# Third ReLU product block ahead of the output blocks, and three buffers placed anew

**Profile.** One profiled execution on the slowest core, in us unless ns is written; L12 is line 12 of the kernel. 1 busy time (PEld: TensorE's weight loads), 2 busy tenths in 40 slices (PEclk: granted clock), 3 DMA queues, 4 the chain that ended last, 5 costly groups with the idle time before them and its releaser, 6 DMA issues.

```text
span 275.7 us, 4496 instructions
## 1 busy us (share of the span) xinstructions
PE 268.2 (97%) x1574; PEld 211.3 (77%) x1574; DVE 185.7 (67%) x457; ACT 158.7 (58%) x362; POOL 36.3 (13%) x63
## 2 busy tenths in 40 slices
PE   8999999999999999999999999999999999997995
PEld 7544478888788888888888888888888888776884
DVE  0487388878898992798950897688503579999200
ACT  1141588889999982753553407675234577873410
POOL 1011017777133230000000000000000000000000
PEclk9999999999999999999999999999999999999999
DMA  6999625545652000000000000000030000000421
GB/s 200 367 376 330 258 56 183 180 122 163 218 157 76 4 2 0 5 2 0 0 0 0 2 0 0 1 2 0 0 140 14 0 0 1 2 0 0 152 86 66
DMA packets 12152, 21.83 MB, mean 79 GB/s; under 512 B 1760, under 2 KB 2272, under 8 KB 12000
## 3 DMA queue, kind: packets, MB, share of 16 engines
q1 hardware_dynamic: 10976, 20.52, 22.5%
q10 hardware_dynamic: 1152, 1.01, 1.1%
HBM read 18.37 MB, written 3.15 MB: 78 GB/s over the span
## 4 chain that ended last, share of the span: by engine, by line
PE 81%; DVE 12%; ACT 5%; issue 1%
PE ps L530 16%; PE ps L532 16%; PE ps L531 16%; PE ps L414 9%; PE ps L501 7%; PE ps L461 6%; PE ps L479 6%; DVE hgB L1109 4%; ACT prob L671 3%; DVE hgA L1109 2%; PE ps L487 2%; PE ps L429 2%; DVE hglA L1122 2%; DVE hgA L1116 1%; DVE hgB L1116 1%; PE ps L425 1%
## 5 line engine op out<-in xcount | busy, mean ns | idle before, releaser
L671 ACT ACTIVATE prob<-prob,low 128x256 f32<-128x256 f32 (+1 forms) x96 | 46.0, 484 | 4.3 <-DVE low L927 4.3
L530 PE MATMUL ps<-gh,Wh 128*128 128x512 f32 x96 | 37.3, 389 | 0.0
L531 PE MATMUL ps<-gl,Wh 128*128 128x512 f32 x96 | 37.3, 389 | 0.0
L532 PE MATMUL ps<-gh,Wl 128*128 128x512 f32 x96 | 37.3, 389 | 0.0
L785 ACT ACTIVATE h<-ps 128x512 f32<-128x512 f32 x24 | 14.4, 598 | 37.9 <-PE ps L532 37.9
L1109 DVE SCALAR_TENSOR_TENSOR hgA<-h,cw,hgA 128x512 f32<-128x512 f32 x32 | 21.9, 747 | 19.2 <-ACT hgA L797 19.2
L952 DVE SCALAR_TENSOR_TENSOR g<-xT,cw,g 128x512 f32<-128x512 f32 x48 | 32.8, 744 | 2.2 <-ACT g L710 2.2
L927 DVE CUSTOM_DVE_ANT_0 prob<-ps,bias 128x256 f32<-128x256 f32 x80 | 30.0, 413 | 2.6 <-PE ps L461 2.6
L530 PE MATMUL ps<-hghA,w2h 128*128 128x512 f32 x64 | 25.2, 393 | 0.9 <-DVE hglA L1122 0.9
L531 PE MATMUL ps<-hglA,w2h 128*128 128x512 f32 x64 | 24.9, 390 | 0.0
L532 PE MATMUL ps<-hghA,w2l 128*128 128x512 f32 x64 | 24.9, 389 | 0.0
(11 more groups left out here) (92 smaller groups left out, 511.0 us busy)
## 6 DMA issues: line engine op xcount, KB each, us to landing
q_rows<-in_q SPq DMA_DIRECT2D x12, 256.0 KB, 4.3
kW<-in_k SPq DMA_DIRECT2D x12, 256.0 KB, 4.3
v_own<-in_v SPq DMA_DIRECT2D x12, 256.0 KB, 3.0
out<-xT SPq DMA_DIRECT2D x5, 512.0 KB, 2.9
w<-in_w SPq DMA_DIRECT2D x8, 256.0 KB, 10.1
v_win<-in_v SPq DMA_DIRECT2D x10, 192.0 KB, 3.0
prob<-in_wval SPq DMA_DIRECT2D x1, 1024.0 KB, 9.5
win<-in_win SPq DMA_DIRECT2D x1, 1024.0 KB, 11.8
```

What stands on the lines that cost most here:

```text
L530: pe.matmul(out, w_hi, x_hi, start=first, stop=False)
L531: pe.matmul(out, w_hi, x_lo, start=False, stop=False)
L532: return pe.matmul(out, w_lo, x_hi, start=False, stop=final)
L671: act.activation(part, part, ACT.Exp, scale=-1.0, bias=low[:, t % 2, i:i + 1], accum_out=total[:, t % 2, i:i + 1]).then_inc(exp_done, 1)
```

**Timings so far.**

| what | value |
|---|---|
| time of the profiled execution | 277.47 us |
| its span | 275.7 us |
| TensorE matmul busy | 268.2 us, 97% |
| VectorE busy | 185.7 us, 67% |
| ScalarE busy | 158.7 us, 58% |
| granted TensorE clock | 1.00 throughout |
| VectorE busy from 200 to 210 us | 0.00 us |
| TensorE busy from 230 to 240, 240 to 250, 250 to 260 us | 9.58, 9.56, 8.52 us |
| ReLU of a 128x512 tile on ScalarE (L785) | 598 ns |
| two taps of a pair on VectorE (L1109, four instructions) | 2.65 us |

**Reference program.**

```python
x = attention(q, k, v)                      # banded, 8 heads, merged to (2, 768, 512)
# first gated block, kernel of 5
gate = sigmoid(conv5(x));  g = gate * (x @ w_val)
x = g @ w_out                               # (2, 768, 512)
# second gated block, kernel of 3
h = np.maximum(x @ w_in, 0.0)               # (2, 768, 1024)
conv_out = sum(conv_w[k] * hp[:, k:k + S, :] for k in range(3))   # hp: h padded by 1 on both sides
gate = 1.0 / (1.0 + np.exp(-conv_out))
return h * gate @ w_out
```

**Modification.** The ReLU products of chunk 2 go ahead of the output products of chunk 0. So that they can, chunk 2's split g has its own buffers, `gh_last` and `gl_last`, over the memory of x. Chunk 1 takes hgB and chunk 2 hgA; the banks of the output products, the waits and the queues of ScalarE and VectorE follow. A pad of 128 bytes moves x to a multiple of 256 bytes, and a later pad is smaller by as much, so that everything behind stays in place.

```diff
--- before.py
+++ after.py
@@ -52,6 +52,10 @@
             return ctx.enter_context(nc.semaphore(name))
 
 
+        sb("x_to_256_bytes", [P, 32])
+        over_x = ExitStack()
+        gh_last, gl_last = sb("gh_last", [P, CT, N], f32r, over_x), sb("gl_last", [P, CT, N], f32r, over_x)
+        over_x.close()
         xT = sb("xT", [P, CT, B, XROW])
         ident = sb("ident", [P, P])
         blank = sb("blank", [P, P])
@@ -61,7 +65,7 @@
         nf = sb("nf", [P, 4])
         nneg = sb("nneg", [P, 4])
         nval = sb("nval", [P, 2])
-        sb("to_256_bytes", [P, 48])
+        sb("to_256_bytes", [P, 16])
         over_W = ExitStack()
         hghB, hglB = sb("hghB", [P, FT, N], f32r, over_W), sb("hglB", [P, FT, N], f32r, over_W)
         over_W.close()
@@ -156,7 +160,8 @@
         sb("h_to_256_bytes", [P, 40])
         gh, gl = sb("gh", [P, CT, N], f32r), sb("gl", [P, CT, N], f32r)
 
-        hgh, hgl, hg = (hghA, hghA, hghB), (hglA, hglA, hglB), (hgA, hgA, hgB)
+        hgh, hgl, hg = (hghA, hghB, hghA), (hglA, hglB, hglA), (hgA, hgB, hgA)
+        ghs, gls = (gh, gh, gh_last), (gl, gl, gl_last)
         ost = lambda c: xT[:, :, c % 2, PAD1:PAD1 + N]
 
         ps = ctx.enter_context(nc.psum_tensor("ps", [P, 8, 512], f32))
@@ -168,7 +173,7 @@
         WB = lambda i: ps[:, i, :]
         VB = lambda c, m: ps[:, (4 if c else 0) + m, :]
         HB = lambda m: ps[:, m % 4, :]
-        OB = lambda c, m: ps[:, (0 if c == CHUNKS - 1 else 4) + m, :]
+        OB = lambda c, m: ps[:, (0 if c == 1 else 4) + m, :]
 
 
         n_in, win_in, wv_in, cw_in = sem("n_in"), sem("win_in"), sem("wv_in"), sem("cw_in")
@@ -596,7 +601,7 @@
                         pe.wait_ge(relu_done, FT * c + m - 3)
                     for k in ks:
                         cols = slice(m * P, (m + 1) * P)
-                        last = product(HB(m), Wh[:, k, cols], Wl[:, k, cols], gh[:, k, :], gl[:, k, :], k == 0, k == CT - 1)
+                        last = product(HB(m), Wh[:, k, cols], Wl[:, k, cols], ghs[c][:, k, :], gls[c][:, k, :], k == 0, k == CT - 1)
                     if ks[-1] == CT - 1:
                         last.then_inc(h_mm, 1)
 
@@ -620,9 +625,9 @@
                         if k == 0 and c == 0:
                             pe.wait_ge(g_mul, CT * 2 + m + 1)
                         elif k == 0 and c == 1:
+                            pe.wait_ge(relu_done, FT * CHUNKS - 3 + m)
+                        elif k == 0:
                             pe.wait_ge(o_free, m + 1)
-                        elif k == 0:
-                            pe.wait_ge(relu_done, FT * CHUNKS - 3 + m)
                         cols = slice(m * P, (m + 1) * P)
                         last = product(OB(c, m), w2h[:, k, cols], w2l[:, k, cols], hgh[c][:, k, :], hgl[c][:, k, :], k == 0, k == FT - 1)
                         if k == FT - 1:
@@ -633,9 +638,9 @@
             hid(0)
             val(2)
             hid(1)
+            hid(2)
             pe.wait_ge(w2l_done, FT)
             out(0, range(CT))
-            hid(2)
             out(1, range(CT))
             out(2, (0, 1))
             out(2, (2,))
@@ -723,10 +728,10 @@
                 gate1_of(c, 1)
 
             def split_g(c, j):
-                if j == 0 and c > 0:
-                    act.wait_ge(h_mm, FT * c)
+                if j == 0 and c == 1:
+                    act.wait_ge(h_mm, FT)
                 act.wait_ge(g_mul, CT * c + 2 * j + 2)
-                act.activation(gh[:, 2 * j:2 * j + 2, :], g[:, 2 * j:2 * j + 2, :], ACT.Copy).then_inc(gh_done, 1)
+                act.activation(ghs[c][:, 2 * j:2 * j + 2, :], g[:, 2 * j:2 * j + 2, :], ACT.Copy).then_inc(gh_done, 1)
 
             with act.If(banded(act)):
                 for i in range(H):
@@ -789,9 +794,9 @@
                 if gg == 0 and c == 0:
                     act.wait_ge(v_mm, CT * CHUNKS)
                 elif gg == 0 and c == 1:
+                    act.wait_ge(h_mm, FT * CHUNKS)
+                elif gg == 0:
                     act.wait_ge(o_mm, CT)
-                elif gg == 0:
-                    act.wait_ge(h_mm, FT * CHUNKS)
                 for m in (2 * gg, 2 * gg + 1):
                     act.wait_ge(relu_done, FT * after + m + 1)
                     act.activation(pieces(hg[c][:, m, :], c), h_cols(m, c, -1), ACT.Copy, scale=cw2[:, m, 0:1]).then_inc(tap0_2, 1)
@@ -835,6 +840,8 @@
             relu(1, 1)
             first_tap2(0, 1)
             gates2(0, 0)
+            split_g(2, 0)
+            split_g(2, 1)
             relu(1, 2)
             high2(0, 0)
             first_tap2(0, 2)
@@ -844,33 +851,33 @@
             first_tap2(0, 3)
             gates2(0, 2)
             high2(0, 2)
+            relu(2, 0)
             gates2(0, 3)
-            split_g(2, 0)
-            split_g(2, 1)
             high2(0, 3)
 
-            act.wait_ge(xl_later, CT * 2)
-            for m in range(CT):
-                copy_out(0, m)
-            relu(2, 0)
+            for gg in range(1, 4):
+                relu(2, gg)
             first_tap2(1, 0)
-            relu(2, 1)
             first_tap2(1, 1)
             gates2(1, 0)
-            relu(2, 2)
-            high2(1, 0)
             first_tap2(1, 2)
             gates2(1, 1)
-            relu(2, 3)
-            high2(1, 1)
+            high2(1, 0)
             first_tap2(1, 3)
             gates2(1, 2)
+            high2(1, 1)
+            gates2(1, 3)
+            high2(1, 2)
+            high2(1, 3)
+
+            act.wait_ge(xl_later, CT * 2)
             first_tap2(2, 0)
-            high2(1, 2)
-            gates2(1, 3)
+            copy_out(0, 0)
+            copy_out(0, 1)
             first_tap2(2, 1)
+            copy_out(0, 2)
+            copy_out(0, 3)
             gates2(2, 0)
-            high2(1, 3)
             first_tap2(2, 2)
             gates2(2, 1)
             high2(2, 0)
@@ -1023,7 +1030,7 @@
             def gated1_low(c, j):
                 dve.wait_ge(gh_done, 2 * c + j + 1)
                 two = slice(2 * j, 2 * j + 2)
-                dve.tensor_tensor(gl[:, two, :], g[:, two, :], gh[:, two, :].bitcast(f32), ALU.subtract).then_inc(gl_done, 1)
+                dve.tensor_tensor(gls[c][:, two, :], g[:, two, :], ghs[c][:, two, :].bitcast(f32), ALU.subtract).then_inc(gl_done, 1)
 
             with dve.If(banded(dve)):
                 dve.wait_ge(iotas, 2)
@@ -1149,41 +1156,28 @@
                 gated1(2, m)
             taps2(0, 1)
             gated2(0, 0)
-            low2(0, 0)
-            taps2(0, 2)
-            gated2(0, 1)
-            low2(0, 1)
-            taps2(0, 3)
-            gated2(0, 2)
-            low2(0, 2)
-            gated2(0, 3)
             gated1_low(2, 0)
             gated1_low(2, 1)
+            low2(0, 0)
+            for gg in (2, 3):
+                taps2(0, gg)
+                gated2(0, gg - 1)
+                low2(0, gg - 1)
+            gated2(0, 3)
             low2(0, 3)
-            taps2(1, 0)
-            taps2(1, 1)
-            gated2(1, 0)
-            low2(1, 0)
-            taps2(1, 2)
-            gated2(1, 1)
-            low2(1, 1)
-            taps2(1, 3)
-            gated2(1, 2)
-            taps2(2, 0)
-            low2(1, 2)
-            gated2(1, 3)
-            taps2(2, 1)
-            gated2(2, 0)
-            low2(1, 3)
-            taps2(2, 2)
-            gated2(2, 1)
-            low2(2, 0)
-            taps2(2, 3)
-            gated2(2, 2)
-            low2(2, 1)
-            gated2(2, 3)
-            low2(2, 2)
-            low2(2, 3)
+            for c in (1, 2):
+                taps2(c, 0)
+                taps2(c, 1)
+                gated2(c, 0)
+                taps2(c, 2)
+                low2(c, 0)
+                gated2(c, 1)
+                taps2(c, 3)
+                low2(c, 1)
+                gated2(c, 2)
+                gated2(c, 3)
+                low2(c, 2)
+                low2(c, 3)
 
 
 def kernel(**inputs):
```

**Outcome.** The kernel now needs 1.1% less time.

The changed kernel took 274.32 us (median of 6 runs, 273.65 to 275.2) against 277.08 us for the kernel before (6 runs, 276.44 to 277.86). The ratio is 0.9887, 95% interval 0.9866 to 0.9908; the two medians alone give 0.990, which lies inside it. The medians differ by 2.8 us, and by the interval the gain is between 2.5 and 3.7 us. The profiled execution took 274.46 us, with a span of 271.8 us.

The account below looks back on a forecast made before the run. TensorE was taken to bound the last third, with three late stops waiting for VectorE. Sum: 276.95 us before, less 3.5 for the stops, plus 0.3 allowance, gives 273.8 us, range 273.0 to 275.4.

Parts of the forecast that it names:

- three stops for VectorE: Late in the run, largest ahead of the third chunk's output products: TensorE waits for VectorE; the change removes all three.
- the prediction said from 223: VectorE before the change: works without a break from 223 us, as the third ReLU block came after the first output block.
- the prediction said near 205: VectorE after the change: the second chunk's taps start near 205 us instead of 223, their 20 us under the first output block.
- the stops at 3.5 us: Last four TensorE blocks of 96 products: took 90.5 us, need 87.0 at 0.68 us per three; the missing 3.5 go.
- The allowance of 0.3 us for a late bank: Third ReLU block: a few tenths allowed for the tight freeing of its first bank, entered in the sum as +0.3 us.
- The tight place: Third ReLU block's first bank: ScalarE's ReLU frees it near 191.8 us, TensorE wants it at 192.9; tight but holds.
- The move of x: Placement of x in memory: moving it by 128 bytes was expected to change nothing.
- rival: Third ReLU block reading x's memory: 96 products at 0.28 us instead of 0.227, about 279 us; chance of slower 0.03.

**Why the prediction was right, and where its terms were off.**

**What bounds the kernel.** The prediction said that TensorE bounds the last third, with three stops for VectorE. This is shown, and it is the main cause of the measured outcome: the change lets VectorE start the second chunk's taps earlier, so that it no longer delivers late. In the kernel before, VectorE had nothing to do from 197 to 211 us, and could start the second chunk's second convolution in earnest only when the third ReLU block, placed behind the first output block, delivered; from 228 us it worked without a break (the prediction said from 223; there is one hand-over of 1.13 us just before 228) and still delivered late three times, at 237, 243 and 253 us. The chain that ended last ran through VectorE up to the third of these, so that one alone set the end; the prediction added up all three, which gives the same total. With one tap of the last chunk left out of the kernel before (VectorE busy for 180.7 us instead of 185.7, nothing else) the stops were gone and the kernel took 274.1 us, ratio 0.9886, the same as the change's 0.9887, which leaves no work out. The change got there by starting VectorE sooner: its taps of the second chunk began at 204.63 us (the prediction said near 205), and TensorE stood nowhere after that. The Trainium skill ("Perfetto Trace Analysis", Optimization Strategies) advises: "When the matmul engine is idle waiting for other engines to finish their work, optimize those engines that are blocking the critical path". The traces agree, with an addition that matters here: VectorE's busy time did not fall (185.7 and 185.9 us); only its idle time moved.

**The size.** The prediction put the stops at 3.5 us, as the 90.5 us that the last four blocks of TensorE took less 87.0 for them at full pace. The four blocks took 87.2 us in the trace, not 87.0, as three products start every 0.681 us rather than 0.68; the gain on that stretch was 3.3 us. The allowance of 0.3 us for a late bank was not needed: no stop appeared. These two slips, 0.2 and 0.3 us, go opposite ways and all but cancel. The sum came to 273.8 us, 0.5 us under the measured 274.32; 0.13 us of that is the time before, 276.95 us in the prediction and 277.08 over all six runs. The measured gain is 2.8 us with an interval of 2.5 to 3.7, so the 3.3 us of the trace is inside it; that the medians show less is within the spread of the executions (273.65 to 275.2).

**The tight place.** The prediction had the first bank of the third ReLU block free near 191.8 us and wanted at 192.9, a margin of 1.1 us. In the trace ScalarE's ReLU pair began at 190.41, and so freed the first bank near 191.0 (ReLU of 0.6 us), and TensorE wanted it at 181.43 + 48 x 0.227 = 192.3: a margin of 1.3 us. The place is as dangerous as it looked. With those ReLU results moved behind the first chunk's last gate and rounding, and nothing else changed, TensorE stopped for 2.12 us, which cost 2.4 us in the trace, and the kernel took 277.2 us, ratio 0.9993 with 0.9967 to 1.002. That median lies between five executions near 276.3 us at full granted clock and five near 278.3 us at a mean clock of 0.994, so the stop itself took most of the gain and the clock the rest.

**The move of x.** The prediction expected the move by 128 bytes to change nothing. This is the step that missed, by 0.6 us, out of sight of the total. For VectorE's taps, which read x in both kernels, the place does not count: they took 744 and 747 ns in two traces at the lower place and 748 and 746 ns at the higher. But the change also makes TensorE read the last chunk's split g out of x's memory, and there the place counts: with x 128 bytes lower the last ReLU block took 0.6 us longer, in two traces of two (21.7 us against 21.1 from its first to its last high-by-high product). The prediction had this mechanism only as a rival (0.28 us for each product, 279 us in all), and did not connect it with the pad that takes it away. With x lower the matmuls came about 0.233 us apart, a small part of the way from 0.227 to the rival's 0.28.

**Not a matter of buffers.** With TensorE's order put back alone (and the last chunk's first ReLU results moved, as the queues would else block one another), and the new buffers and queues kept, the kernel took 287.2 us, as TensorE stood for 11.71 us ahead of the second output block.

**What to carry to other kernels.**

When the bounding engine stops late in a run for an engine that works there without a break, look for the idle time of that second engine further back (here 14 us ending at 211), and for what it was waiting for: a block of the bounding engine that can be exchanged with its neighbour moves the second engine's work forward without adding any. Then check every short wait that the exchange creates, above all the freeing of banks behind other work in a queue, because on an engine without slack a stop is paid in full: one ReLU pair behind one gate and one rounding cost 2.4 us of the 3.3 gained on that stretch, and in half of the executions, those with a lower mean clock, all of it. A new buffer that TensorE reads needs its start looked at too; here 128 bytes were worth 0.6 us per block of 96 matmuls.

**What the runs showed of the hardware that was not expected.**

**A place 128 bytes lower slows the stream of matmuls.** Same matmuls, same weights, and only the moving operands (and x around them) 128 bytes lower in each partition: records of 394 ns instead of 389, starts about 0.233 us apart instead of 0.227, twice the same. The kernel's pads are laid so that the faster place is a multiple of 256 bytes and the slower one 128 bytes off; the traces show no addresses, other places were not tried, and what in the read makes the difference stays open.

**The granted clock fell in a long stop, and may have fallen around a short one.** In the one run with the order of the blocks put back (287.21 us), TensorE stood for 11.71 us. The granted clock was 1.00 before, 0.50 (1.2 GHz of 2.4) from 227 us, with TensorE standing, and still 0.50 as work resumed at 236.62; it was back at 1.00 by 241. In between nine matmul intervals (236.62 to 240.62) took 4.0 us instead of 2.0, so the stop cost about 13.7 us rather than 11.7. The spans differ by 13.6 us (285.4 against 271.8), and the time came out 1.2 us above the 286 us that was worked out before it ran, at full clock. The stops of 0.42, 0.44, 1.48 and 2.12 us left the clock at 1.00 in the traces that show them. But with the stop of 2.12 us five of ten executions, none of them traced, had a mean granted clock of 0.994 and took about 2 us longer than the other five. The Trainium skill ("TensorE: Matmul & The Clock Gate", What's actually happening) puts it so: "the default state is throttled, and activity releases the throttle"; the trace agrees, with 0.50 in the stop and 1.00 again once the matmuls ran. The same page of the Trainium skill (Wait — 56ns, not 53.3ns?) gives N ÷ 1.2 GHz from start to start at the lower clock, 426.7 ns for 512 columns; the trace agrees, with 0.43 us from 238.06 to 238.49.
